# Attention and mixture-of-experts kernel: a 64-column last tile, row maxima in two products, and a new order on three engines

### Which function is being tuned?

```
def _attn_ref(q, k, v):                      # (4, 8, 576, 64) float32
    mask = block_i >= block_j                # blocks of 64 tokens
    scores = np.where(mask, scale * np.matmul(q, k.transpose(0, 1, 3, 2)), -1000000000.0)
    scores = scores - np.max(scores, axis=-1, keepdims=True)
    attn = np.exp(scores)
    attn = attn / (np.sum(attn, axis=-1, keepdims=True) + 1e-09)
    return np.matmul(attn, v)
...
    logits = x @ w_gate                      # 2304 x 512 @ 512 x 8
    noisy_logits = logits + np.log1p(np.exp(x @ w_noise)) * noise
    top2 = np.argpartition(-noisy_logits, 2, axis=1)[:, :2]
...
            out[mask] += top2_w[mask, k, None] * (np.maximum(x[mask] @ w1[e], 0.0) @ w2[e])
...
    return ((h * np.clip(h + 3.0, 0.0, 6.0) / 6.0) @ w_out)      # h = x @ w_in
```

### What was edited?

In the last tile the stationary operand shrinks from 128 columns to 64 in `scores` (key tile 4), `outputs` (query tile 4; its streamed columns go from 128 to 96, and key tile 4 contracts over 64 rows) and `v_gates` (token tile 4; streamed columns from 128 to 32). The first heads keep the full width in places, so that the padding is written once. `max_row` places the maxima of the five tiles in columns 96, 64 and 32 of two stationary blocks, so it takes two products in place of four; ScalarE copies the row in three pieces in place of two. Two of the three products of output tile 2 go ahead of a product for the maxima. ScalarE takes the row of maxima ahead of the rounding of q, and two of the four exponentials ahead of the rounding of k. GpSimd sends the token numbers of batch 0 in two groups of five, and those of batch 1 all together behind the last head.

```diff
@@ -155,7 +155,9 @@
         v_tr = [sb(att, f"v_tr{i}", [P, SP_], F32) for i in range(2)]
         gates = sb(att, "gates", [P, DC, WN], F32)
         gate_raw = sb(att, "gate_raw", [P, DC, G2], F32)
-        negmax = [sb(att, f"negmax{i}", [P, FULL, MROW + 2], F32R) for i in range(2)]
+
+        negmax = [sb(att, f"negmax{i}", [P, 2, MROW + 2], F32R) for i in range(2)]
+        MAX_AT = [(0, MROW), (0, BLK), (1, MROW), (1, BLK), (0, BLK // 2)]
         ident_r = sb(att, "ident_r", [P, P], F32R)
         rsum = sb(att, "rsum", [P, 2, NT], F32)
         head_lg = sb(att, "head_lg", [P, NT, G2], F32)
@@ -374,7 +376,7 @@
         HOT_AT = (30, 31)
 
         IN_FRONT = 2
-        SEND_AT = [STEP_AT[0][8] + 4, STEP_AT[0][8] + 4 + NT]
+        SEND_AT = {STEP_AT[0][8] + 2: range(NT), STEP_AT[0][8] + 5: range(NT, NK)}
 
         FIRST_AT = (5, 6, 7, 9)
 
@@ -757,16 +759,14 @@
 
             for h in range(4, BH):
                 low_parts(h)
-                for b, at in enumerate(SEND_AT):
-                    if at <= h < at + NT:
-                        send(b, (2 * (h - at), 2 * (h - at) + 1))
+                if h in SEND_AT:
+                    send(0, SEND_AT[h])
                 if h >= 6 and h % 3 == 0 and (h - 6) // 3 < WPE:
                     split((h - 6) // 3)
-                for b, at in enumerate(SEND_AT):
-                    if at <= h < min(at + NT, BH - 1):
-
-                        pool.wait_ge(tokens_sent, 16 * NK * b + 32 * (h - at + 1))
-            send(1, range(2 * (BH - SEND_AT[1]), NK))
+                if h in SEND_AT:
+
+                    pool.wait_ge(tokens_sent, 16 * SEND_AT[h][-1] + 16)
+            send(1, range(NK))
 
             def gather(cols, j, known=N):
 
@@ -879,13 +879,18 @@
 
                 r = h % RING
                 act.wait_ge(row_out, h + 1)
-                a.activation(q_aux[MROW:MROW + 1, r, 0:512], bank[MROW:MROW + 1, ROW_BANK, :], ACT.Copy)
-                a.activation(q_aux[MROW:MROW + 1, r, 512:S], bank[BLK:BLK + 1, ROW_BANK, 0:BLK], ACT.Copy
+
+                row = q_aux[MROW:MROW + 1, r, 0:FULL * P].rearrange("p (n i q) -> p n i q", n=2, i=2)
+                for i, at in enumerate((MROW, BLK)):
+                    a.activation(row[:, :, i, :], bank[at:at + 1, ROW_BANK, 0:2 * P].rearrange("p (n q) -> p n q", n=2),
+                                 ACT.Copy)
+                a.activation(q_aux[MROW:MROW + 1, r, FULL * P:S], bank[BLK // 2:BLK // 2 + 1, ROW_BANK, 0:BLK], ACT.Copy
                              ).then_inc(row_placed, 1)
 
-            def exps(h):
-
-                for n, (lo, hi) in enumerate(EXP_PARTS):
+            def exps(h, parts):
+
+                for n in parts:
+                    lo, hi = EXP_PARTS[n]
                     act.wait_ge(st_ready, 4 * h + n + 1)
                     if n == 0 and h >= 2:
                         act.wait_ge(pv_ready, h - 1)
@@ -920,12 +925,13 @@
                     act.wait_ge(ident_made, 1)
                     a.activation(ident_r[:], ident[:], ACT.Copy).then_inc(ident_ready, 1)
             for h in range(3, BH + 3):
+                max_row(h - 3)
                 if h < BH:
                     high_q(h)
-                max_row(h - 3)
+                exps(h - 3, (0, 1))
                 if h < BH:
                     high_k(h)
-                exps(h - 3)
+                exps(h - 3, (2, 3))
                 if h in SOFTPLUS_AT:
                     softplus(SOFTPLUS_AT.index(h))
             def t_unit_hi(num, at_bank, j):
@@ -1125,8 +1131,8 @@
                 dve.wait_ge(max_ready, 4 * h + n + 1)
                 if n == 0 and h >= 2:
                     dve.wait_ge(row_out, h - 1)
-                at = (t, MROW) if t < FULL else (0, BLK)
-                d.reduce_max(negmax[h % 2][:, at[0], at[1]:at[1] + 1], max_view(t), AX.X, negate=True).then_inc(max_done, 1)
+                n, at = MAX_AT[t]
+                d.reduce_max(negmax[h % 2][:, n, at:at + 1], max_view(t), AX.X, negate=True).then_inc(max_done, 1)
 
             def v_gates(pair):
 
@@ -1595,9 +1601,11 @@
                     pe.wait_ge(gate_placed, 2)
                     pe.wait_ge(side_pads, 1)
                 for t in range(NT):
-                    last = t_.matmul(flat[:, VG_AT + t * 2 * G2:VG_AT + t * 2 * G2 + WN],
-                                     v_tr[pair % 2][:, t * P:(t + 1) * P], gates[:, pair % DC, :],
-                                     start=True, stop=True)
+
+                    m, n = (P, WN) if t < FULL or pair == 0 else (BLK, 2 * G2)
+                    at = VG_AT + t * 2 * G2
+                    last = t_.matmul(flat[0:m, at:at + n], v_tr[pair % 2][:, t * P:t * P + m],
+                                     gates[:, pair % DC, 0:n], start=True, stop=True)
                 last.then_inc(vg_ready, 1)
 
             def rank_tokens(b):
@@ -1626,8 +1634,8 @@
                     pe.wait_ge(row_placed, h)
                 else:
                     pe.wait_ge(ident_ready, 1)
-                for t in range(FULL):
-                    last = t_.matmul(bank[0:MROW + 2, ROW_BANK, t * P:(t + 1) * P], negmax[h % 2][:, t, :],
+                for n in range(2):
+                    last = t_.matmul(bank[0:MROW + 2, ROW_BANK, n * P:(n + 1) * P], negmax[h % 2][:, n, :],
                                      ident_r[:], start=True, stop=True)
                 last.then_inc(row_out, 1)
 
@@ -1646,13 +1654,15 @@
                         pe.wait_ge(exp_done, 4 * h + n - 2)
                     for c, q0, q1 in ST_PIECES[n]:
                         at = ex_at(c, q0)
-                        view, keys = st_view(h, n, at, at + q1 - q0), slice(c * P, (c + 1) * P)
+
+                        m = P if c < FULL or h < 3 else BLK
+                        view, keys = st_view(h, n, at, at + q1 - q0)[0:m], slice(c * P, c * P + m)
                         t_.matmul(view, k_hl[:, r, keys], q_lh[:, r, q0:q1], start=True, stop=False)
                         last = t_.matmul(view, k_aux[0:MROW + 1, r, keys], q_aux[0:MROW + 1, r, q0:q1],
                                          start=False, stop=True)
                     last.then_inc(st_ready, 1)
 
-            def outputs(h, tiles):
+            def outputs(h, tiles, part=None):
 
                 pair, i = h // 2, h % 2
                 for t in tiles:
@@ -1664,10 +1674,12 @@
                         if h >= 2:
                             pe.wait_ge(o_done, h - 1)
                     pe.wait_ge(exp_done, 4 * h + (1, 2, 3, 4, 4)[t])
-                    for c in range(t + 1):
-                        at, v_at = ex_at(c, t * P), (i * NT + c) * ON
-                        last = t_.matmul(bank[:, O_BANK + i, t * ON:t * ON + WN], ex[h % 2][:, at:at + P],
-                                         v_all[pair % 2][:, v_at:v_at + WN], start=c == 0, stop=c == t)
+
+                    m, n = (P, WN) if t < FULL else (P if h < 2 else BLK, ON)
+                    for c in range(*part or (0, t + 1)):
+                        at, v_at, keys = ex_at(c, t * P), (i * NT + c) * ON, P if c < FULL else BLK
+                        last = t_.matmul(bank[0:m, O_BANK + i, t * ON:t * ON + n], ex[h % 2][0:keys, at:at + m],
+                                         v_all[pair % 2][0:keys, v_at:v_at + n], start=c == 0, stop=c == t)
                 if t == FULL:
                     last.then_inc(pv_ready, 1)
 
@@ -1680,10 +1692,11 @@
                     max_row(h + 1)
                 if out_:
                     outputs(h, (0, 1))
+                    outputs(h, (2,), (0, 1))
                 if more:
                     maxima(h + 2, (3,))
                 if out_:
-                    outputs(h, (2,))
+                    outputs(h, (2,), (1, 3))
                 if now:
                     scores(h + 1, (0,))
                 if h == BH - 2:
```

### Where does the old version spend its time?

One profiled execution on the slowest core, in us unless ns is written; L12 is line 12 of the kernel. 1 busy time (PEld: TensorE's weight loads), 2 busy tenths in 40 slices (PEclk: granted clock), 3 DMA queues, 4 the chain that ended last, 5 costly groups with the idle time before them and its releaser, 6 DMA issues.

```text
span 1138.2 us, 18246 instructions
## 1 busy us (share of the span) xinstructions
PE 1115.3 (98%) x6632; PEld 1025.8 (90%) x6633; DVE 500.1 (44%) x1038; ACT 408.9 (36%) x762; POOL 252.7 (22%) x326
## 2 busy tenths in 40 slices
PE   5999999999999999999999999999999999999998
PEld 5999999999889898989998999899999999999997
DVE  6556565768334343434343433544333333333222
ACT  5555555534223332323332333333223222222222
POOL 8566567721110101010101012510010100100000
PEclk9999999999999999999999999999999999999999
DMA  8888777534534343534343735511101110100000
GB/s 191 208 230 191 186 167 165 125 119 147 175 131 167 113 174 104 174 111 166 120 166 120 164 123 150 204 55 38 48 19 47 38 47 18 37 28 0 28 1 28
DMA packets 88703, 128.62 MB, mean 113 GB/s; under 512 B 33532, under 2 KB 43004, under 8 KB 88640
## 3 DMA queue, kind: packets, MB, share of 16 engines
q1 hardware_dynamic: 76128, 96.06, 29.5%
q0 software_dynamic: 7280, 21.77, 6.5%
q10 hardware_dynamic: 5232, 9.96, 3.0%
HBM read 87.52 MB, written 31.06 MB: 104 GB/s over the span
## 4 chain that ended last, share of the span: by engine, by line
PE 96%; DVE 3%; ACT 1%; issue 1%; DVEq 0%; ACTq 0%
PE bank L1551 25%; PE bank L1553 24%; PE bank L1552 24%; PE bank L1669 9%; PE bank L1585 3%; PE bank L1651 2%; PE bank L1650 2%; PE bank L1715 2%; PE bank L1598 2%; PE bank L1630 1%; PE bank L1847 1%; DVE negmax L1129 1%; PE bank L1618 0%; DVE k_aux L1089 0%; ACT xth L933 0%
## 5 line engine op out<-in xcount | busy, mean ns | idle before, releaser
L1522 DVE SCALAR_TENSOR_TENSOR gg<-tt,bank 128x384 f32<-128x384 f32 x96 | 53.2, 554 | 198.6 <-ACT tt L1059 198.6
L1059 ACT ACTIVATE tt<-bank 128x384 f32<-128x384 f32 x96 | 47.2, 492 | 229.1 <-PE bank L1553 227.5
L1669 PE MATMUL bank<-v_aug,ex 128*128 128x128 f32 x960 | 129.3, 277 | 0.0
L1669 PEld LDWEIGHTS bank<-v_aug,ex 128*128 128x128 f32 x960 | 121.8, 192 | 2.3
L1129 DVE TENSOR_REDUCE negmax<-bank 128x1 fp32r<-128x576 f32 (+4 forms) x160 | 83.5, 540 | 82.3 <-PE bank L1585 79.5
L773 POOL DMA_INDIRECT xg<-x_rows,idx x37 | 35.2, 952 | 321.7 <-DVE xtl L1392 313.1
L892 ACT ACTIVATE ex<-bank 128x448 f32<-128x448 f32 (+2 forms) x128 | 61.0, 502 | 84.9 <-PE bank L1651 84.9
L1398 DVE SCALAR_TENSOR_TENSOR ht1l<-bank,ht1h 128x384 fp32r<-128x384 f32 (+1 forms) x64 | 31.4, 490 | 119.5 <-ACT ht1h L937 119.4
L1398 DVE SCALAR_TENSOR_TENSOR ht0l<-bank,ht0h 128x384 fp32r<-128x384 f32 (+1 forms) x64 | 31.4, 490 | 111.9 <-ACT ht0h L937 109.7
L937 ACT ACTIVATE ht1h<-bank 128x384 fp32r<-128x384 f32 (+1 forms) x64 | 28.0, 438 | 145.5 <-PE bank L1553 145.5
L1551 PE MATMUL bank<-xth,wa 128*128 128x256 f32 (+1 forms) x252 | 78.2, 310 | 1.6 <-issue 1.1
(11 more groups left out here) (234 smaller groups left out, 2918.1 us busy)
## 6 DMA issues: line engine op xcount, KB each, us to landing
stage<-in_moe_w SPq DMA_DIRECT2D x64, 512.0 KB, 3.9
y_slots<-gb SPq DMA_DIRECT2D x42, 256.0 KB, 3.8
k_raw<-in_k_t SPq DMA_DIRECT2D x30, 288.0 KB, 5.2
y_slots<-ybuf ACTq DMA_DIRECT2D x15, 512.0 KB, 3.6
v_tr<-in_v_t SPq DMA_DIRECT2D x16, 288.0 KB, 5.2
q_raw<-in_q_t SPq DMA_DIRECT2D x15, 288.0 KB, 4.1
k_aux<-k_hl SPq DMA_DIRECT2D x30, 144.0 KB, 2.9
q_lh<-q_aux SPq DMA_DIRECT2D x30, 144.0 KB, 3.4
```

The costliest lines, as they stand in the source:

```text
L1059: a.activation(tt[:], bank[:, 3 + f % 4, 0:T2], ACT.Relu, bias=0.5, scale=1.0 / 6.0).then_inc(relu_ready, 1)
L1522: d.scalar_tensor_tensor(out=gg[f % 2][:], in0=tt[:], scalar=1.0, in1=bank[:, 3 + f % 4, 0:T2], op0=ALU.min, op1=ALU.mult).then_inc(g_read ...
L1669: last = t_.matmul(bank[:, O_BANK + i, t * ON:t * ON + WN], ex[h % 2][:, at:at + P], v_all[pair % 2][:, v_at:v_at + WN], start=c == 0, sto ...
```

### How fast was the old version?

| | before |
|---|---|
| runs | 1138.42, 1139.2, 1141.24 us |
| profiled execution | 1140.0 us, span 1138.2 us |
| TensorE busy | 1115.3 us (98%), 6,632 matmuls |
| weight loads busy | 1025.8 us (90%) |
| VectorE, ScalarE, GpSimd busy | 500.1 (44%), 408.9 (36%), 252.7 us (22%) |
| chain that ended last | TensorE 96%, VectorE 3%, ScalarE 1% |
| granted clock | 9 (90% or more) in all 40 slices |

### Faster or slower?

New time over old: 1.0114, so slower.

The changed kernel took 1152.49 us (median of four runs, 1149.95 to 1154.53) against 1139.76 us before in the same comparison: ratio 1.0114, 95% interval 1.0096 to 1.0132. It is slower by 12.7 us, where 20 us less were forecast.

What follows compares the result with a forecast made beforehand. TensorE was taken to bound the attention stage; 0.84 us a head, 25 us over 30 heads, less a fifth, made 20 us the likeliest saving: 1119 us, range 1109 to 1134 us.

Steps and rivals of the forecast that it cites:

- strongest counter-case: TensorE, last tile: six width changes per head each lay a 190 ns load bare, 1.1 us against 0.84; about 1148 us; slower 0.06.
- The new orders: Attention stage: the new orders add little, as TensorE has next to no idle time to win back.
- 53 ns a matmul at 64: Output tile 4: small products pace with their weight loads, so 64 columns take about 53 ns, saving 0.53 us a head.
- this case: Output tile 4: if the 128 streamed columns set the 106 ns, 96 give 80 ns, saving only 0.27 us.
- its sum: Per head: output tile 4 0.53, maxima 0.16, scores about 0.10, gates 0.05; 0.84 us, 25 us over 30 heads.
- its rival: TensorE, six width changes a head: each lays a 190 ns load bare, 1.1 us in all; about 1148 us; slower 0.06.
- The term of 0.16 us a head: Row maxima on TensorE: two products fewer save 0.16 us a head, at 80 ns each.
- the rule that what is taken from TensorE comes off the end one for one: Attention stage: TensorE is the bound and the experts start behind it, so its savings shorten the kernel one for one.
- Grouped sends: GpSimd: sends hold it up some microseconds at two heads, so low parts could come late; 0 to 3 us expected.

### Why was the prediction wrong?

The prediction said 1119 us, 20 us less, with nine chances in ten of being faster; the kernel took 1152.5 us, 12.7 us more. It named a loss by changes of width as its strongest counter-case. That loss is there, but the main cause is another.

**The main cause is ScalarE's new turn.** The prediction gave the new orders one sentence: they add little, as TensorE has next to no idle time to win back. It asked what they could win, and gave the delay of what they move back no term and no rival. This step failed. In the changed kernel the rounding of k stands behind exponentials 0 and 1. Behind the rounding in one row stand GpSimd's low part of k, the loads of the next q and k, which overwrite the buffer that the low part reads, and in the same queue the load of v. Before the change the rounding began 1.37 us after the products that turn the maxima into a row (94.74 against 93.37 us), after it 4.96 us (105.64 against 100.68 us), by then also held up by late exponentials. The load of v came about 2.3 us early before: issued at 100.33 us with 5.1 us to landing, needed at 107.69 us. The turn alone moves the rounding back by 2.67 us, more than that, and closes a loop of about 15.2 us for two heads in place of 14.0 us. The changed kernel waits for v in ten heads, 10.6 us in all, and after three of the waits the granted clock falls to 0.50 (1.2 GHz): a score product of 512 columns at 69.19 us is followed by the next start after 0.58 us, where it took 0.34 us before. By the window averages of the clock (0.96 and 0.98 of two stretches of 90 us) that is about 5 us more, an estimate. With the rounding of k put back ahead of the exponentials, and nothing else, the changed kernel took 1138.0 us; with that turn alone the kernel before took 1155.3 us. So the turn is the whole net loss, shown from both sides; what else the change does comes out near zero, because a loss of 5.4 us and a gain of 5.1 us meet.

**The narrow tile: the load's pace was taken for the pace of the products.** In the last tile, where 64 of 128 columns were padding, the change halves the stationary operand. From 106 ns at 128 and 80 ns at 98 stationary columns the prediction worked out 53 ns a matmul at 64, 0.53 us a head in the ten matmuls of the last output tile. The two shapes that it compared also differ in kind: the outputs are products of two float32 operands, the maxima are not. With 64 stationary columns kept, ten matmuls of the outputs took 1.38 us with 128 streamed columns and 1.11 us with 96: 0.84 ns for a streamed column, so that 128 of them alone account for 107 ns. The loads did get shorter (136 ns in place of 192 ns), to no use. The prediction named this case, with 80 ns and a gain of 0.27 us, but gave it too little weight.

The Trainium skill (TensorE: Matmul & The Clock Gate, LDWEIGHTS) puts a load at its columns divided by 1.2 in ns; for 98 and 128 columns that is 82 and 107 ns, estimates by that page, and the trace's paces of 80 and 106 ns lie near them. For 64 columns it would be 53 ns, an estimate too, but no run here shows that pace. As the streamed columns alone account for the 106 ns, the agreement does not show that the load set it.

**The changes of width cost more than the tile gains.** The prediction left them out of its sum for want of a row, and its rival took 190 ns for each of six a head. Around the last output tile there are three: to 64 stationary columns, to 64 rows as well for the last product, and back. They cost some 0.40 us a head: the ten matmuls took 1.11 us, and 0.10 us more than before was lost in front of them, where ten times 96 streamed columns come to 0.81 us. Against a gain of 0.27 us (ten times 107 ns less ten times 80 ns) that is a loss of about 0.14 us a head. The gate products go the same way (1.22 us for ten in place of 1.04 us); only the two score matmuls gain (0.12 us in place of 0.18 us). In sum the narrow tile alone made the kernel 5.4 us slower (1144.4 us, ratio 1.0045), where some 20 us were to be gained. The Trainium skill (TensorEngine Tiling (Array Packing), Key Properties) says that a change of the tiling mode drains TensorE; the lost time would fit that, but whether these products change the mode, and whether it is a drain or a load laid bare, was not told apart here.

**The maxima in two products were sized well, and still gained nothing alone.** The term of 0.16 us a head was right (0.15 us in place of 0.32 us), but by itself the kernel took 1139.0 us. What failed is the rule that what is taken from TensorE comes off the end one for one, since it is busy for 90 of 90 us. Behind these products stand six matmuls of the outputs and then a score product that has to wait for VectorE's reduction of query tile 4. It started 0.06 us after that reduction's end in the kernel before and again with the shorter products, so the saving became a wait. With two of the three products of output tile 2 moved into that place besides, which the prediction counted for next to nothing, the kernel took 1133.9 us, ratio 0.9958: 5.1 us less.

**Grouped sends.** The prediction allowed 0 to 3 us for them. They were not run alone, nor was the row of maxima ahead of the rounding of q. The gain of 5.1 us and the loss of 5.4 us set off against each other leave about 1139 us, and the changed kernel with only the rounding of k put back took 1138.0 us: no cost of the two shows in what is left.

### What carries over to other kernels?

When a small engine's order changes, follow what is moved back through every queue that stands behind it, up to the transfers, and compare the delay with how early each of them lands: here a rounding of 0.7 us, on an engine busy for little more than half of the stage, decided 14.5 us. When a product gets shorter, look at which wait ends next in front of the following one, and move work there; a share of 90 busy us in 90 did not show that wait. Before a narrower stationary operand is counted as a gain, find out whether its load or the streamed columns set the pace: in the outputs here it was the streamed columns, and each change of width cost time besides.

### What did the runs show of the hardware?

In the outputs, products of two float32 operands, a streamed column costs 0.84 ns per matmul (0.27 us for 320 columns). So 128 streamed columns account for the 106 ns of the full width by themselves; whether a load of 128 columns would take as long is not shown.

Going to 64 stationary columns and back cost about 0.40 us for three changes in the outputs, while around the two narrow score matmuls no such cost showed. Why the two differ stays open.

Of the ten waits of the changed kernel for v, those of 1.36, 1.56 and 1.74 us were followed by some 3 us each at a granted clock of 0.50, those of 1.39 and 1.79 us were not, and the others were shorter (1.08 us at most). In the kernel before with the exponentials moved alone one of the ten, of 1.64 us, was followed by such a stretch, and one of 1.97 us was not. So the length of a wait did not decide it by itself.
